# Gate columns of the folded weight: from four wide products and two transpositions to 32 narrow products

## What was changed

G is no longer made transposed. Each of the eight 128-row blocks of w_out (t) is multiplied directly: a 128x128 block of the transposed w_out is stationary, the 16 gate columns move, and four such products (kt) add up to 16 columns of bank 4. That makes 32 products, two in each of the 16 steps j of the tiles i = 2 and i = 3, one after the first and one after the second of the step's three W matmuls. gT, its copy, the two transpositions and their semaphores go; ScalarE and VectorE read the 16 columns of two blocks at a time from bank 4. The transposed w_out comes in four pieces of 512 KB as before, but a piece now holds two blocks t over all kt. The gate weights are loaded once and not twice (32 KB for 64 KB).

```diff
-            def G1_product(kt):
-                pe.wait_ge(woT_in[kt], 16)
-                for j in range(4):
-                    g = pe.matmul(bank[4][j * GW:(j + 1) * GW, 0:GF], wgg[:, kt * GW:(kt + 1) * GW],
-                                  woT[:, kt * FF + j * GF:kt * FF + (j + 1) * GF], start=(kt == 0), stop=(kt == KD - 1))
-                if kt == KD - 1:
+            gate = [0]
+
+            def G1_product():
+                t, kt = divmod(gate[0], KD)
+                if gate[0] % (2 * KD) == 0:
+                    pe.wait_ge(woT_in[t // 2], 16)
+                g = pe.matmul(bank[4][:, t * LG:(t + 1) * LG], woT[:, woT_col(t, kt):woT_col(t, kt) + P],
+                              wgg[:, kt * LG:(kt + 1) * LG], start=(kt == 0), stop=(kt == KD - 1))
+                gate[0] += 1
+                if gate[0] == KF * KD:
                     g.then_inc(g1_done, 1)
 
-            def G1_turn():
-                pe.wait_ge(gT_ok, 1)
-                for h in range(2):
-                    g = pe.transpose(bank[6][:, h * P:(h + 1) * P], gT[:, h * P:(h + 1) * P], ident[:, :])
-                g.then_inc(g1_turned, 1)
-
-            def W_part(it, n, j):
+            def W_part(it, n, j, gates=False):
...
+                if gates:
+                    pe.matmul(dst, wh, oh_j, start=(j == 0), stop=False)
+                    G1_product()
+                    pe.matmul(dst, wh, ol_j, start=False, stop=False)
+                    G1_product()
+                    return pe.matmul(dst, wl, oh_j, start=False, stop=(j == KF - 1))
                 return product3(dst, wh, wl, oh_j, ol_j, j == 0, j == KF - 1)
...
-                def between(j):
-                    if (i, j) == (2, 3):
-                        pe.wait_ge(wg_in, 16)
-                        G1_product(0)
-                    if (i, j) == (2, 6):
-                        G1_product(1)
-                    if (i, j) in ((3, 0), (3, 2)):
-                        G1_product(2 + j // 2)
-                    if (i, j) == (3, 6):
-                        pe.wait_ge(const_ok, 1)
-                        G1_turn()
...
+                if i == 2:
+                    pe.wait_ge(wg_in, 16)
+                if i == 3:
+                    pe.wait_ge(const_ok, 1)
                 if i < len(w_order) - 1:
+                    W_half(it, n, i in (2, 3))
                     attend(0, i - 2, fold_scored(i))
...
                     if i == 3:
-                        act.wait_ge(g1_turned, 1)
-                        for j in range(4):
-                            g = act.activation(woh_pair(2 * j, DM, WXC), gate_pair(j), ACT.Copy)
+                        act.wait_ge(g1_done, 1)
+                        for j in range(0, KF, 2):
+                            g = act.activation(woh_pair(j, DM, WXC), bank[4][:, j * LG:(j + 2) * LG].rearrange("p (j c) -> p j c", c=LG),
+                                               ACT.Copy)
                         g.then_inc(g1_hi, 1)
...
-                if i == 3:
-                    act.wait_ge(g1_done, 1)
-                    act.activation(gT[:, :], bank[4][:, 0:GF], ACT.Copy).then_inc(gT_ok, 1)
...
-        "w_outT": w_out.T,
-        "w_gates": np.concatenate([gates, gates], axis=1).reshape(-1, P, 2 * gates.shape[1]).transpose(1, 0, 2).reshape(P, -1),
+        "w_outT": w_out.T.reshape(-1, P, nj // 2, 2 * P).transpose(2, 1, 0, 3).reshape(nj // 2, P, -1),
+        "w_gates": gates.reshape(-1, P, gates.shape[1]).transpose(1, 0, 2).reshape(P, -1),
```

More of the change, by code:

```diff
@@ L56, in build @@
     LG = 2 * E
-    GW = 2 * LG
-    GF = FF // 4
     HALF = DM // 2
@@ L116, in build @@
         mask, side = put("mask", 4 * P), put("side", 2 * 4 * WIN)
-        gT = put("gT", 2 * P)
-        put("raw_room", 4 * P)
+        put("raw_room", 6 * P)
         attn_end = put.o
@@ L126, in build @@
         rec = put("rec", 4 * 3)
-        wgg = put("wgg", KD * GW)
+        wgg = put("wgg", KD * LG)
         L = put("logits", NT * LG)
@@ L220, in build @@
         wg_in = sem("wg_in")
-        woT_in = [sem(f"woT_in{kt}") for kt in range(KD)]
+        woT_in = [sem(f"woT_in{i}") for i in range(KF // 2)]
         wo_in = [sem(f"wo_in{i}") for i in range(KF)]
@@ L226, in build @@
         wo_hi, wo_lo, w3_hi, w3_lo = sem("wo_hi"), sem("wo_lo"), sem("w3_hi"), sem("w3_lo")
-        g1_done, gT_ok, g1_turned = sem("g1_done"), sem("gT_ok"), sem("g1_turned")
-        g1_hi, g1_lo = sem("g1_hi"), sem("g1_lo")
+        g1_done, g1_hi, g1_lo = sem("g1_done"), sem("g1_hi"), sem("g1_lo")
         W_done, W_hi, W_lo = sem("W_done"), sem("W_hi"), sem("W_lo")
@@ L349, in w_count, with woT_col @@
             return w_order.index((it, n)) + 1
-        def gate_pair(j):
-            return bank[6][:, 0:2 * P].rearrange("p (h c) -> p h c", c=P)[:, :, j * GW:j * GW + LG]
+        def woT_col(t, kt):
+            return t // 2 * 2 * DM + (kt * 2 + t % 2) * P
         def wcol(e, part, lo, c):
@@ L389, in load_w12, with load_woT @@
                 sp.dma_start(wr[:, kt * FF:(kt + 1) * FF], src[kt * P:(kt + 1) * P, :]).then_inc(w12_in[i], 16)
-            def load_woT(kt):
-                sp.dma_start(woT[:, kt * FF:(kt + 1) * FF], w_outT[kt * P:(kt + 1) * P, :]).then_inc(woT_in[kt], 16)
+            def load_woT(i):
+                cols = slice(2 * i * DM, (2 * i + 2) * DM)
+                sp.dma_start(woT[:, cols], w_outT[i]).then_inc(woT_in[i], 16)
             def load_wo(n, i):
@@ L534, in W_first_two, with W_half @@
                         W_quarter(it, j)
-            def W_half(it, n, between=lambda j: None):
+            def W_half(it, n, gates=False, between=None):
                 i = w_order.index((it, n))
@@ L545, in W_half @@
                         pe.wait_ge(wo_lo, KF // 2 + j // 2 + 1)
-                    mm = W_part(it, n, j)
-                    between(j)
+                    mm = W_part(it, n, j, gates)
+                    if between and j == 2:
+                        between()
                 mm.then_inc(W_done, 1)
@@ L609, in _ @@
                     continue
-                def between(j):
-                    if (i, j) == (2, 3):
-                        pe.wait_ge(wg_in, 16)
-                        G1_product(0)
-                    if (i, j) == (2, 6):
-                        G1_product(1)
-                    if (i, j) in ((3, 0), (3, 2)):
-                        G1_product(2 + j // 2)
-                    if (i, j) == (3, 6):
-                        pe.wait_ge(const_ok, 1)
-                        G1_turn()
-                    if (i, j) == (len(w_order) - 1, 2):
-                        value(0, LAST)
-                W_half(it, n, between)
+                if i == 2:
+                    pe.wait_ge(wg_in, 16)
+                if i == 3:
+                    pe.wait_ge(const_ok, 1)
                 if i < len(w_order) - 1:
+                    W_half(it, n, i in (2, 3))
                     attend(0, i - 2, fold_scored(i))
+                else:
+                    W_half(it, n, between=lambda: value(0, LAST))
             def chunk(cc, c, b, final):
@@ L1088, in own @@
                         dve.wait_ge(g1_hi, 1)
-                        for j in range(4):
-                            g = wo_lo_out(2 * j, DM, WXC, gate_pair(j))
+                        for j in range(0, KF, 2):
+                            g = wo_lo_out(j, DM, WXC, bank[4][:, j * LG:(j + 2) * LG].rearrange("p (j c) -> p j c", c=LG))
                         g.then_inc(g1_lo, 1)
```

## The computation

```python
def _moe_ref(x, w1, w2, w3, w_out):          # x: 2304 x 512, d_ff 1024
    a = x @ w1
    b = x @ w2
    h = a * b @ w3
    return (h @ w_out).astype(np.float32)

def _moe2_ref(x, w_gate, w_output_gate, w1, w2):   # both gates: 512 x 8
    logits = x @ w_gate
    e_idx = np.argmax(logits, axis=1)
    ...
    eom = 1.0 / (1.0 + np.exp(-(x @ w_output_gate)))
    ...
    out[mask] = gate_w[mask, None] * eom[mask, e, None] * ye
```

## Where the time went without the edit

| | before |
|---|---|
| time, median of 3 | 703.73 us |
| profiled execution, its own time | 704.37 us |
| its span | 702.3 us |
| PE busy | 694.6 us (99%) |
| PE weight loads busy | 631.0 us (90%) |
| DVE busy | 368.4 us (52%) |
| ACT busy | 268.6 us (38%) |
| mean granted TensorE clock | 0.999 |
| chain that ended last | PE 97%, DMA 2%, SPq 1% |

### Its profile

How to read it: one execution, slowest core, us unless ns; L and a number is a source line. 1 busy time by engine, 2 the same in 40 slices (tenths; PEclk the granted TensorE clock), 3 DMA queues, 4 the chain that set the end, 5 groups by cost and what they waited for, 6 DMA issues and landing times.

```text
span 702.3 us, 14662 instructions
## 1 busy us (share of the span) xinstructions
PE 694.6 (99%) x5045; PEld 631.0 (90%) x5046; DVE 368.4 (52%) x693; ACT 268.6 (38%) x652; POOL 106.1 (15%) x173
## 2 busy tenths in 40 slices
PE   8999999999999999999999999999999999999997
PEld 6899999999999999999999998788888888888885
DVE  5597546346355625624653578745466544652211
ACT  5545342233243233314322254444455534542121
POOL 7110001000100100010010001222222222212211
PEclk9999999999999999999999999999999999999999
DMA  9873102411411330230017043854456644411110
GB/s 333 310 248 126 53 27 74 120 50 49 127 40 30 107 106 27 72 118 28 24 53 255 16 166 135 286 162 155 138 176 224 217 154 160 159 35 45 33 45 30
DMA packets 29485, 82.76 MB, mean 118 GB/s; under 512 B 3517, under 2 KB 3645, under 8 KB 29440
## 3 DMA queue, kind: packets, MB, share of 16 engines
q1 hardware_dynamic: 24400, 66.66, 28.5%
q0 software_dynamic: 5040, 15.47, 6.5%
HBM read 72.68 MB, written 10.49 MB: 118 GB/s over the span
## 4 chain that ended last, share of the span: by engine, by line
PE 97%; DMA 2%; SPq 1%; issue 0%; POOLq 0%; ACT 0%; ACTq 0%
PE bank L479 29%; PE bank L481 28%; PE bank L480 28%; PE bank L590 3%; PE bank L566 3%; PE bank L755 3%; DMA qk<-in_qk 2%; PE bank L733 1%; PE bank L578 1%; PE bank L715 1%; SPq L392 0%; SPq L396 0%; SPq L383 0%; PE bank L710 0%; POOLq L82 0%
## 5 line engine op out<-in xcount | busy, mean ns | idle before, releaser
L479 PE MATMUL bank<-Wh,abh 128*128 128x272 f32 (+1 forms) x288 | 84.3, 293 | 0.0
L481 PE MATMUL bank<-Wh,abl 128*128 128x272 f32 (+1 forms) x288 | 82.0, 285 | 0.0
L1111 DVE TENSOR_TENSOR wbuf<-raw,wbuf 128x1024 f32 (+1 forms) x64 | 75.3, 1221 | 12.5 <-ACT wbuf L882 12.4
L480 PE MATMUL bank<-Wl,abh 128*128 128x272 f32 (+1 forms) x288 | 81.8, 284 | 0.0
L1310 DVE TENSOR_TENSOR hTl<-bank,hTh 128x512 fp32r<-128x512 f32 x44 | 28.4, 686 | 97.4 <-ACT hTh L930 93.8
L1132 DVE TENSOR_TENSOR ab_f<-bank,a_sb 128x384 f32<-128x384 f32 x48 | 26.8, 557 | 93.7 <-PE bank L481 92.8
L479 PE MATMUL bank<-wbuf,hTh 128*128 (+1 forms) x176 | 70.8, 402 | 0.3 <-issue 0.3
L479 PE MATMUL bank<-wbuf,xsTh 128*128 (+1 forms) x176 | 70.4, 400 | 0.0
L481 PE MATMUL bank<-wbuf,hTl 128*128 (+1 forms) x176 | 68.8, 391 | 0.0
L481 PE MATMUL bank<-wbuf,xsTl 128*128 (+1 forms) x176 | 68.7, 390 | 0.0
L480 PE MATMUL bank<-wbuf,xsTh 128*128 (+1 forms) x176 | 68.6, 390 | 0.0
(11 more groups left out here) (208 smaller groups left out, 1443.2 us busy)
## 6 DMA issues: line engine op xcount, KB each, us to landing
raw<-in_expert_w SPq DMA_DIRECT2D x64, 512.0 KB, 4.4
qk<-in_qk SPq DMA_DIRECT2D x24, 448.0 KB, 4.1
vv<-in_v SPq DMA_DIRECT2D x24, 384.0 KB, 3.1
x_rows<-x_sb POOLq DMA_DIRECT2D x18, 256.0 KB, 2.7
w3r<-in_w3T SPq DMA_DIRECT2D x8, 512.0 KB, 3.8
wo<-in_w_out SPq DMA_DIRECT2D x8, 256.0 KB, 8.8
woT<-in_w_outT SPq DMA_DIRECT2D x4, 512.0 KB, 8.5
w1r<-in_w SPq DMA_DIRECT2D x4, 512.0 KB, 5.1
```

The source lines that it names most:

```text
L479: pe.matmul(dst, lh, rh, start=first, stop=False)
L480: pe.matmul(dst, lh, rl, start=False, stop=False)
L481: return pe.matmul(dst, ll, rh, start=False, stop=last)
L1111: dve.tensor_tensor(wbuf[:, bass.ds(wcol(e, part, 1, c * PC), PC)], raw[part * NP1 + c][:, :], f32(wbuf[:, bass.ds(wcol(e, part, 0, c * PC ...
```

## Measured

Slower: a run takes 0.62% more time than it did.

The changed kernel takes 708.14 us (median of 4 executions, 707.3 to 708.69), the kernel before 703.59 us beside it (4 executions, 703.28 to 704.37). The ratio is 1.0062, 95% interval 1.0044 to 1.008: slower by 4.4 us, between 3.1 and 5.6. The profiled execution took 707.28 us at a mean granted clock of 1.0; that is the fastest of the changed kernel, while the one profiled before (704.37 us) was the slowest of its four.

The account below looks back on a forecast made before the run. The prediction took TensorE, busy 99% from 14 to 25 us, to bound the kernel. It summed +6.9 - 3.2 - 0.6 + 0.2 = +3.3 us on 703.7 and predicted 706.9 us, range 705.2 to 708.2.

Parts of the forecast that it names:

- 32 narrow products: Third and fourth tiles: each product needs two 128x128 loads, 0.215 us, adding about 6.9 us for 32.
- What was removed: On TensorE, four groups with gate weights stationary, 3.0 us, and two transpositions, about 0.1 us each, go: together 3.2 us.
- The filled wait: Behind the third W tile, its longer products fill TensorE's 0.6 us wait for qk, taking 0.6 us off.
- The gate columns coming later: At the fourth tile's end, the last product ends just before it; 0.2 us of waiting for the copies allowed.
- The strongest case for a faster kernel: Narrow products' loads hide behind neighbouring W matmuls: under 0.1 us each, 3 us or less for 32, 703.1 us; faster 0.05.

## Looking back

### Why the prediction was right

**Main cause.** The change replaced four groups of wide products and two transpositions (3.25 us) by 32 narrow products (7.1 us). These are bound by their weight loads, and none of it hides. A 128x128 fp32 operand needs two loads of 0.11 us; the W matmuls around step at 0.118 us and have a load of 0.11 us each themselves, so the loads stand in a row. A step of three W matmuls grew from 0.354 to 0.80 us, 0.223 us for each product, 7.1 us for 32. The forecast had 0.215 and 6.9 us, taken from rank products with a stationary operand of the same shape and 24 moving columns elsewhere in the kernel. The runs bear it out from four sides: with 64 moving columns instead of 16 the kernel took 708.2 us, the same; with the products in two blocks one still cost 0.223 us; an added fp32r product, with one load, cost 0.11 us; an added fp32 product cost 0.22 us.

An fp32r product has one matmul record as well as one load, so that run alone doesn't say which of the two is paid for. A fixed price of 0.11 us for such a pair is not what the traces show elsewhere: in the kernel before, the 24 loads and matmuls of the scores, with 64x64 operands, took 0.82 us together (19.05 to 19.87), 0.034 us each. That the price goes by the columns of the load is shown by no run cleanly.

The Trainium skill, page "TensorE: Matmul & The Clock Gate", section "LDWEIGHTS (loading the stationary operand)", puts a load at its columns over 1.2 GHz, by which, as an estimate, 128 columns would be 107 ns; the 0.11 us here agree. They do so at full clock only: with each product twice, the loads at half clock took 0.21 us each, and there the measurement decides.

**What was removed.** For the four groups of wide products and the two transpositions the forecast had 3.2 us. In the trace before, each group put 0.77 us between two W matmuls that step at 0.12 us, and made the next step 0.11 us longer, 0.76 us in all; the two transpositions took 0.21 us:

```profile
23.86 0.28 PE L481 MATMUL bank<-xTl,w3l 128*128 128x256 f32 x1
23.98 0.38 PE L497 MATMUL bank<-ident,gT 128*128 128x128 f32 x2
24.11 0.36 PE L479 MATMUL bank<-xTl,w3h 128*128 128x256 f32 x1
24.31 0.28 PE L480 MATMUL bank<-wol,w3h 128*128 128x256 f32 x1
```

From 23.86 to 24.31 are 0.45 us for what would be two steps of 0.12. Four groups and the transpositions together are 3.25 us. A group also held a delay: the load of its first 128x32 operand began 0.31 us behind the load before it, where full-width loads are 0.11 to 0.12 us apart. The run that added a product with a 128x32 operand beside each shows the same, 0.33 us, and such a product cost 0.36 us, more than a full one.

**The filled wait.** The forecast took 0.6 us off because the longer third tile would cover TensorE's wait for the queries and keys (qk). The wait was 0.61 us before and is not in the trace after. With all products moved to the fourth tile it came back, at 1.8 us.

**The gate columns coming later.** The last product now ends just before the fourth tile does, and the forecast allowed 0.2 us of waiting for the copies behind it. TensorE waits 0.25 us there, and the way from the fourth tile to the next became 0.14 us longer.

**The sum.** 7.1 - 3.25 - 0.6 + 0.14 = 3.4 us, and the stretch from the third tile to the first of part 1 grew by 3.3 us (11.75 to 15.05). The forecast was 3.3 us, on 703.7 us, which is 707.0; it was written as 706.9. Measured were 708.14 us.

**What the sum lacked, and where luck had a part.** The median lies 0.06 us inside the range of 705.2 to 708.2, and two of the four executions (708.33 and 708.69 us) lie above it; that the range held at its upper end was luck. By the ratio the change costs 4.4 us, in the stretch 3.3, so about 1 us lies elsewhere. The traces show that time outside the stretch differs between executions by that much. With 64 moving columns the stretch was 15.09 us, nearly the same, and the profiled execution had a mean clock of 1.0 as well, but took 708.14 us and not 707.28: its third tile began 0.46 us later (14.52 instead of 14.06), and the rest came behind the stretch. Over the changed kernel and its six variants the third tile began between 13.32 and 14.65 us. The profiled executions were the changed kernel's fastest and the slowest of the kernel before, so a part of the 1 us can be such scatter. Another candidate is the granted clock: the executions of the changed kernel took 707.3, 707.95, 708.33 and 708.69 us at mean clocks of 1.0, 0.999, 0.998 and 0.998, and with the products in two blocks a mean of 0.998 was 3.4 us at 1.2 GHz, worth about 1.5 us. But the one trace of the changed kernel shows no such fall, and the kernel before took 703.14 and 704.13 us at 0.998 too. How the last microsecond divides stays open.

**The other way round.** The strongest case for a faster kernel was that the loads hide behind the W matmuls, a product under 0.1 us. Doubling the products at full clock refutes it: 0.22 us for each added one.

### What to carry to other kernels

Price a narrow product by its weight loads, not by its columns: find a product of the same stationary shape and type in the trace and take the distance of load starts. Before operands are swapped to save a transposition, price the loads on both sides; here four groups of four wide products on narrow operands (0.76 us a group) became 32 products of 0.22 us. And the variants with more narrow products, or with all of them in one tile, ran up to 41 us at half clock, so look at the granted clock of every variant before its time is put down to its instructions.

### What the runs showed of the hardware

The granted clock can fall while TensorE is never idle by the records. With the products twice, it was 1.00 up to 19 us and 0.50 from there to 53 us at a busy share of 1.00, and the kernel took 729.78 us, 14.6 more than the 715.2 that the loads account for. With one fp32r product added to each it fell between 17 and 18 us in the profiled execution, and one execution of four kept 1.0 (710.29 us against 722.03 to 724.82). With the products in two blocks it fell for 3.4 us, 0.8 us behind the first block and in the midst of the scores. In these runs what TensorE did before the fall was, for the greater part, load upon load with few moving columns behind them: a block of 16 products, or steps of three W matmuls with four products among them, 1.03 or 1.24 us long. The changed kernel has two in a step of 0.80 us, and its trace kept 1.00. But with all products in the fourth tile the clock fell before the first of them had run: behind full W matmuls and a wait of 1.78 us, 0.1 us into the scores. So narrow products are not the only thing a fall can follow, and what sets one off is not shown. The Trainium skill, page "TensorE: Matmul & The Clock Gate", section "Why this matters for your kernels", asks for no long idle gaps between bursts of matmuls to keep the clock; the runs with added products differ from it in that the clock was lost without any gap, and the measurement decides.

Once lost, the clock did not come back among narrow products. In all five traces with a fall it returned during plain W matmuls: with the fp32r product added it was 0.50 from 18 to 48 us, and the matmuls of the first tile without narrow products, from 44.21 us on, stepped at 0.23 us instead of 0.125 until the clock came back within that tile. At half clock the loads are slower too, 0.21 us for 128x128 instead of 0.11.

A weight load of 128x128 starts about when the matmul before it does: in the changed kernel the load at 14.06 us beside the W matmul at 14.06. A load of 128x32 behind a full-width one started only 0.21 us after that matmul had begun.
